# New orders at the beginning, at the attention's end and between the Fourier batches, with sums written in a row and queries scaled by ScalarE

## The diff under test

- Beginning: head 0's four blocks of high rows, brought by DMA before, are copied by ScalarE (`a1q`), VectorE (`a1k`, upper half) and GpSimd (`a1k`, lower half, and `a2q`). The low rows stay with DMA, one of them now issued by SyncE. The first sign bits and their scaling are done in two halves. The first two hash products and the scores of units 2 and 3 use banks 4 to 7, which the ring did not hold; the first hash of a later pair, the splits of heads 2 and 3 and their stacking come one or two steps later.
- Attention: the sums are written in a row (`take_sums`), and GpSimd's `scale_x` puts them in order of queries as it reads. The scaling of the queries goes from GpSimd (128 rows) to ScalarE (64 rows), which does it right before its cast.
- Attention's end: `gate_value`, `lo_gv` and `hi_gv` are defined earlier, with the same bodies. The first four gated values come before the last unit's sums in VectorE's order, the first three casts of them likewise in ScalarE's. The first two folds of batch 0 come earlier.
- Fourier part: the unfolding of the first three row tiles goes from VectorE to GpSimd and is placed among the folds; ScalarE's copies of them come before the second batch's spectra.

```diff
-HASH_1 = 3
+HASH_1 = 4
+FIRST_BANKS = {("first", 0): 4, ("first", 1): 6, ("s", 2): 4, ("s", 3): 6}
...
-    uses = [("first", 0), ("first", 1)]
+    uses = []
     for i in range(FIRST, UNITS):
-        if 0 <= i + S_LEAD < UNITS:
+        if 0 <= i + S_LEAD < UNITS and ("s", i + S_LEAD) not in FIRST_BANKS:
             uses.append(("s", i + S_LEAD))
...
+        def pair_bank(kind, i):
+            if (kind, i) in FIRST_BANKS:
+                return FIRST_BANKS[kind, i]
+            return 2 * (RING_AT[kind, i] % RING)
+
         def ring(kind, i):
 
-            bank = 2 * (RING_AT[kind, i] % RING)
+            bank = pair_bank(kind, i)
             return psum[:, bank:bank + 2, 0:HALF]
...
         def set_count(n):
 
-            return 128 * (n // SETS + 1) - (32 if n % SETS == 0 else 0)
+            return 128 * (n // SETS + 1) - (96 if n % SETS == 0 else 0)
...
-            def stack_hi(n):
-
-                s, hi = n % SETS, bits(qk_hi[n % 2][:, :])
+            def stack(n):
+
+                s, hi, lo = n % SETS, bits(qk_hi[n % 2][:, :]), bits(qk_lo[n % RAWS][:, :])
                 sp.wait_ge(qk_hi_ready, n + 1)
...
                 sp.dma_start(bits(a1k[s][0:D, :]), hi[D:P, :]).then_inc(set_loaded[s], 16)
                 sp.dma_start(bits(a1k[s][D:P, :]), hi[D:P, :]).then_inc(set_loaded[s], 16)
                 sp.dma_start(bits(a2q[s][0:D, :]), hi[0:D, :]).then_inc(set_loaded[s], 16)
-
-            def stack(n):
-
-                s, lo = n % SETS, bits(qk_lo[n % RAWS][:, :])
-                stack_hi(n)
                 low_qk_wait(sp, n)
...
             load_qk(0)
             sp.dma_start(proj_raw[:, :], proj).then_inc(proj_loaded, 16)
             load_qk(1)
-            stack_hi(0)
+            sp.dma_start(ident[:, :], ident_in).then_inc(ident_loaded, 16)
+            sp.wait_ge(first_lo, 1)
+            sp.dma_start(bits(a2k[0][0:D, :]), bits(qk_lo[0][D:P, :])).then_inc(set_loaded[0], 16)
+            stack(1)
             load_v(0)
-            sp.dma_start(ident[:, :], ident_in).then_inc(ident_loaded, 16)
+            stack_bits(1)
             load_qk(2)
             load_qk(3)
-            stack(1)
             load_v(1)
-            stack_bits(1)
             for m in range(2):
                 load_wa(m)
             sp.dma_start(conv_c[:, :], conv_w).then_inc(conv_loaded, 16)
...
-                if i % (2 * T) == 11 and 0 < pair + 2 < NPAIR and i > 0 or i == 1:
-                    stack(2 if i == 1 else 2 * (pair + 2))
+                if i % (2 * T) == 11 and 0 < pair + 2 < NPAIR and i > 0 or i == 2:
+                    stack(2 if i == 2 else 2 * (pair + 2))
                 if i % (2 * T) == 4 and 0 < pair + 1 < NPAIR:
                     stack_bits(2 * (pair + 1))
-                if i % (2 * T) == 5 and 1 < pair + 1 < NPAIR or i == 2:
+                if i % (2 * T) == 5 and 1 < pair + 1 < NPAIR or i == 3:
                     stack(2 * (pair + 1) + 1)
                 if i % (2 * T) == 6 and 0 < pair + 1 < NPAIR:
...
-            def scale_qk(n):
-
-                pool.wait_ge(qk_loaded[n % RAWS], 16 * (n // RAWS + 1))
-                pool.wait_ge(pen_loaded, 16)
-                pool.tensor_tensor(qk_raw[n % RAWS][:, :], qk_raw[n % RAWS][:, :], pencol[:, 1:2].to_broadcast([P, S]),
-                                   ALU.mult).then_inc(qk_scaled, 1)
...
-                pool.tensor_tensor(xT[rows, slot * S:(slot + 1) * S], sums[rows, :], rec_b[rows, :], ALU.mult).then_inc(x_ready, 1)
+                by_query = lambda ap: ap.rearrange("r (p t) -> r p t", t=T)
+                pool.tensor_tensor(by_query(xT[rows, slot * S:(slot + 1) * S]), sums[rows, :].rearrange("r (t p) -> r p t", t=T),
+                                   by_query(rec_b[rows, :]), ALU.mult).then_inc(x_ready, 1)
...
                 if i == FIRST:
-                    scale_qk(2)
-                    scale_qk(3)
-                if i % (2 * T) == 6 and 1 < pair + 2 < NPAIR:
-                    scale_qk(2 * (pair + 2))
-                if i % (2 * T) == 7 and 1 < pair + 2 < NPAIR:
-                    scale_qk(2 * (pair + 2) + 1)
-                if i % (2 * T) == 9 and 1 < pair + 2 < NPAIR or i == 0:
-                    lo_qk(2 if i == 0 else 2 * (pair + 2))
-                if i % (2 * T) == 11 and 1 < pair + 2 < NPAIR or i == 1:
-                    lo_qk(3 if i == 1 else 2 * (pair + 2) + 1)
+                    pool.wait_ge(qk_hi_ready, 1)
+                    for dst, rows in ((a1k, slice(D, P)), (a2q, slice(0, D))):
+                        pool.tensor_tensor(dst[0][rows, :], bits(qk_hi[0][rows, :]), ones[rows, 0:1].to_broadcast([D, S]),
+                                           ALU.mult).then_inc(first_rows, 1)
+                    pool.wait_ge(first_rows, 4)
+                if i % (2 * T) == 9 and 1 < pair + 2 < NPAIR or i == 2:
+                    lo_qk(2 if i == 2 else 2 * (pair + 2))
+                if i % (2 * T) == 11 and 1 < pair + 2 < NPAIR or i == 3:
+                    lo_qk(3 if i == 3 else 2 * (pair + 2) + 1)
...
+            def unfold_first(t):
+
+                pool.wait_ge(u_step, 2 * (t + 1))
+                up, down, twice = y[:, t * C + CH:(t + 1) * C], y[:, t * C:t * C + CH], un[:, t * C:(t + 1) * C]
+                pool.tensor_tensor(twice[:, 1:CH + 1], up, down, ALU.add).then_inc(unfold_step, 1)
+                pool.tensor_tensor(twice[:, C - 1:CH:-1], up[:, 0:CH - 1], down[:, 0:CH - 1], ALU.subtract).then_inc(unfold_step, 1)
+                pool.tensor_tensor(twice[:, 0:1], up[:, CH - 1:CH], down[:, CH - 1:CH], ALU.subtract).then_inc(unfold_step, 1)
+                pool.wait_ge(unfold_step, 3 * (t + 1))
+                pool.sem_inc(unfolded, 1)
...
             for b in range(B):
                 for k in range(T):
                     lo_fold(b, k)
+                    if b == 1 and k == 3:
+                        unfold_first(0)
+                        unfold_first(1)
+            unfold_first(2)
...
+                act.wait_ge(qk_loaded[n % RAWS], 16 * (n // RAWS + 1))
+                act.activation(qk_raw[n % RAWS][0:D, :], qk_raw[n % RAWS][0:D, :], ACT.Copy, scale=SCALE).then_inc(qk_scaled, 1)
                 act.wait_ge(qk_scaled, n - 1)
                 act.wait_ge(hashed, n // 2)
+                if n == 2:
+                    act.wait_ge(first_rows, 4)
                 act.wait_ge(set_loaded[(n - 2) % SETS], set_count(n - 2))
                 act.copy(qk_hi[n % 2][:, :], qk_raw[n % RAWS][:, :]).then_inc(qk_hi_ready, 1)
...
             def stack_first_lo():
 
-                lo = bits(qk_lo[0][:, :])
                 act.wait_ge(first_lo, 1)
-                act.dma_start(bits(a1q[0][D:P, :]), lo[0:D, :]).then_inc(set_loaded[0], 16)
-                act.dma_start(bits(a2k[0][0:D, :]), lo[D:P, :]).then_inc(set_loaded[0], 16)
+                act.dma_start(bits(a1q[0][D:P, :]), bits(qk_lo[0][0:D, :])).then_inc(set_loaded[0], 16)
 
             def first_scale_kbits():
 
-                act.wait_ge(first_ksign, 1)
-                act.activation(a2k[0][PEN:MX, :], bits(a2k[0][PEN:MX, :]), ACT.Copy, scale=BIG).then_inc(first_kbits, 1)
+                for half in range(2):
+                    cols = slice(half * HALF, (half + 1) * HALF)
+                    act.wait_ge(first_ksign, half + 1)
+                    act.activation(a2k[0][PEN:MX, cols], bits(a2k[0][PEN:MX, cols]), ACT.Copy, scale=BIG).then_inc(first_kbits, 1)
...
             hi_qk(0)
+            act.wait_ge(qk_hi_ready, 1)
+            act.copy(a1q[0][0:D, :], bits(qk_hi[0][0:D, :])).then_inc(first_rows, 1)
             hi_qk(1)
...
                 if i == UNITS + 2:
                     sigmoids(0)
+                    for m in range(CT - 1):
+                        hi_gv(0, m)
...
-                if i % (2 * T) == 8 and 1 < pair + 2 < NPAIR or i == -1:
-                    hi_qk(2 if i == -1 else 2 * (pair + 2))
-                if i % (2 * T) == 10 and 1 < pair + 2 < NPAIR or i == 0:
-                    hi_qk(3 if i == 0 else 2 * (pair + 2) + 1)
+                if i % (2 * T) == 8 and 1 < pair + 2 < NPAIR or i == 1:
+                    hi_qk(2 if i == 1 else 2 * (pair + 2))
+                if i % (2 * T) == 10 and 1 < pair + 2 < NPAIR or i == 2:
+                    hi_qk(3 if i == 2 else 2 * (pair + 2) + 1)
...
             def copy_u(r, t):
 
                 act.wait_ge(unfolded, HT * r + t + 1)
+                if isinstance(r, int) and r == 0:
+                    act.wait_ge(stats_ready, 2 * (t + 1))
...
-            for i in range(2 * CT):
+            for i in range(CT - 1, 2 * CT):
                 hi_gv(0, i)
...
+            hi_fold(0, 0)
+            hi_fold(0, 1)
             for i in range(2 * CT):
                 hi_gv(1, i)
-                if i < T:
-                    hi_fold(0, i)
+                if 2 + i < T:
+                    hi_fold(0, 2 + i)
...
             for chunk in range(3):
                 hi_w1(chunk)
+            for t in range(HT):
```

(106 more changed lines are left out.)

## What the kernel has to compute

```python
# 1. attention with hashed buckets: B, H, S, D = 2, 8, 768, 64
scale = 1.0 / np.sqrt(D)
q_bits = (np.einsum('bhsd,dk->bhsk', q, proj) > 0)      # 6 bits
k_bits = (np.einsum('bhsd,dk->bhsk', k, proj) > 0)
mask = q_bucket[:, :, :, None] == k_bucket[:, :, None, :]
scores = np.where(mask, scale * q @ k.T, -1e9)
attn = exp(scores - max) / (sum + 1e-09)
x = attn @ v                                            # then (B, S, H * D)
# 2. gated values: causal depthwise convolution of 5 taps
gate = sigmoid(conv(x, conv_w))
x = (gate * (x @ w_val)) @ w_out                        # 512 x 512 weights
# 3. Fourier mixing and feed-forward
mixed = real(fft(fft(x, axis=1), axis=2))
u = x + mixed
un = (u - mean(u)) / sqrt(var(u) + 1e-06)
out = u + relu(un @ w_ch1) @ w_ch2                      # hidden width 2048
```

## The kernel as it stood

| what | before |
|---|---|
| time, median of 3 runs | 670.6 us (669.3 to 675.94) |
| time of the profiled execution | 670.21 us |
| its span in the profile | 668.4 us |
| TensorE busy | 631.5 us (94%) |
| VectorE busy | 385.6 us (58%) |
| ScalarE busy | 308.7 us (46%) |
| GpSimd busy | 240.8 us (36%) |
| from 50 to 240 us: TensorE, VectorE busy | 179.62 and 169.77 us of 190 us |
| from 366 to 390 us: TensorE, VectorE busy | 17.73 and 17.49 us of 24 us |

### One profiled run, no edit

The page is one execution under the profiler, slowest core; times in us unless marked ns, Lnnn a source line. Parts: engine busy times, 40 slices in busy tenths (PEclk is TensorE's granted clock), DMA queues, the critical chain, the costliest instruction groups (busy, mean ns, idle before and its releaser), DMA issues.

```text
span 668.4 us, 10389 instructions
## 1 busy us (share of the span) xinstructions
PE 631.5 (94%) x3684; PEld 579.7 (87%) x3684; DVE 385.6 (58%) x613; ACT 308.7 (46%) x611; POOL 240.8 (36%) x262
## 2 busy tenths in 40 slices
PE   3899989899999999899999699999999999999997
PEld 3789989898898989889888599999999999999996
DVE  4578898999898989696756678222221222221112
ACT  4588868687777788454333543321111111111110
POOL 1544565757575468187534365320000000000000
PEclk9799999999999999999999799999999999999999
DMA  8936564655655431111050530001000100010001
GB/s 213 233 98 163 116 163 115 162 135 143 147 152 144 102 90 34 26 45 46 1 189 2 189 127 1 0 1 48 0 0 0 47 0 0 0 48 1 0 1 47
DMA packets 38730, 50.57 MB, mean 76 GB/s; under 512 B 18528, under 2 KB 22880, under 8 KB 38688
## 3 DMA queue, kind: packets, MB, share of 16 engines
q1 hardware_dynamic: 38528, 49.64, 28.0%
q10 hardware_dynamic: 160, 0.39, 0.2%
HBM read 25.00 MB, written 3.19 MB: 42 GB/s over the span
## 4 chain that ended last, share of the span: by engine, by line
PE 71%; DVE 14%; issue 6%; POOL 3%; ACT 3%; DMA 2%; SPq 1%; POOLq 0%; DVEq 0%; ACTq 0%
PE psum L1306 58%; PE psum L1381 4%; DVE neg_max L1011 4%; DVE gate L1054 3%; PE psum L1406 3%; PE psum L1400 2%; PE psum L1399 2%; DVE sums L1029 2%; ACT probs L753 1%; POOL qk_lo L609 1%; POOL xT L629 1%; DVE pb_lo L1017 1%; DVE pa_lo L1017 1%; PE psum L1529 1%; DMA a2q<-qk_hi 1%
## 5 line engine op out<-in xcount | busy, mean ns | idle before, releaser
L1275 DVE SCALAR_TENSOR_TENSOR h_lo<-psum,h_hi 128x384 fp32r<-128x384 f32 x64 | 35.7, 558 | 171.1 <-ACT h_hi L955 171.1
L955 ACT ACTIVATE h_hi<-psum 128x384 fp32r<-128x384 f32 x64 | 31.5, 491 | 177.2 <-PE psum L1306 177.2
L753 ACT ACTIVATE probs<-psum,neg_max 128x768 f32<-128x768 f32 x96 | 87.0, 907 | 26.2 <-DVE neg_max L1011 24.7
L1011 DVE TENSOR_REDUCE neg_max<-psum 128x1 f32<-128x770 f32 x96 | 91.1, 949 | 13.8 <-PE psum L1306 12.9
L1306 PE MATMUL psum<-a1k,a1q 128*128 128x384 f32 x192 | 79.1, 412 | 9.4 <-ACT probs L753 7.3
L1306 PE MATMUL psum<-unt_hi,w_hi 128*128 (+1 forms) x256 | 87.0, 340 | 0.0
L1306 PE MATMUL psum<-unt_lo,w_hi 128*128 (+1 forms) x256 | 86.2, 337 | 0.0
L1306 PE MATMUL psum<-unt_hi,w_lo 128*128 (+1 forms) x256 | 85.9, 336 | 0.0
L1306 PE MATMUL psum<-w_lo,h_hi 128*128 128x512 f32 x192 | 75.9, 395 | 0.0
L1306 PE MATMUL psum<-w_hi,h_lo 128*128 128x512 f32 x192 | 75.8, 395 | 0.0
L1306 PE MATMUL psum<-w_hi,h_hi 128*128 128x512 f32 x192 | 74.6, 389 | 0.0
(11 more groups left out here) (144 smaller groups left out, 1402.0 us busy)
## 6 DMA issues: line engine op xcount, KB each, us to landing
w_raw<-in_w SPq DMA_DIRECT2D x8, 1024.0 KB, 7.9
qk_raw<-in_qk SPq DMA_DIRECT2D x16, 384.0 KB, 5.4
a1k<-qk_hi SPq DMA_DIRECT2D x32, 192.0 KB, 3.3
a1q<-qk_hi SPq DMA_DIRECT2D x16, 192.0 KB, 2.8
a2q<-qk_hi SPq DMA_DIRECT2D x16, 192.0 KB, 3.5
v<-in_v SPq DMA_DIRECT2D x16, 192.0 KB, 4.1
rec_b<-rec_dram SPq DMA_DIRECT2D x16, 192.0 KB, 3.9
out<-y SPq DMA_DIRECT2D x12, 256.0 KB, 2.1
```

The lines of the kernel that those rows point to most:

```text
L753: act.activation(halves(probs[u % PBUF][:, :]), ring("s", u), ACT.Exp, bias=neg_max[:, col:col + 1], accum_out=den[:, col:col + 1]).then_i ...
L955: act.activation(h_hi[:, (j % 2) * HALF:(j % 2 + 1) * HALF], psum[:, j % 2, 0:HALF], ACT.Relu).then_inc(h_hi_ready, 1)
L1011: dve.tensor_reduce(neg_max[:, col:col + 1], psum[:, bank:bank + 2, 0:HALF + 1], AX.XY, ALU.max, negate=True).then_inc(max_done, 1)
L1275: dve.scalar_tensor_tensor(h_lo[:, half], psum[:, j % 2, 0:HALF], 0.0, bits(h_hi[:, half]), ALU.max, ALU.subtract).then_inc(h_lo_ready, 1)
```

## Forecast, written ahead of the run

It took TensorE (95% busy) and VectorE (89%) to fill the attention, with TensorE idle at the beginning and between Fourier batches. 4 + 3 - 1.5 + 2 + 4.5 = 12 us gained gave 658.6 us, range 651 to 666 (8 in 10).

## Timing with the edit

Run time went down by 1.4%.

| | before | after |
|---|---|---|
| median of 4 runs | 670.11 us (669.3 to 675.94) | 662.19 us (661.65 to 662.47) |
| ratio after to before | | 0.9863, 95% interval 0.9827 to 0.99 |
| span of the profiled execution | 668.4 us | 660.4 us |

The kernel is faster: by 1.2%, 7.9 us, going by the medians, and by 1.4%, some 9 us, going by the ratio, on which the slowest run before (675.94 us) weighs more. This text counts with the 7.9 us. The next fence has part 1 of the page of the kernel after, busy time by engine.

A forecast was written before the change was run, and what follows sets the result against it.

The forecast's parts named there:

- 4 us at the beginning: Beginning: first transposes start near 17 us instead of 21.30, through earlier sign bits and two more pairs of banks; 4 us gained.
- 1.5 in the attention: Attention: 3 us gained from sums written in a row, less 1.5 us lost to ScalarE's 14 scalings ahead of exponentials.
- 2 at its end: Attention's end: shorter TensorE waits for the first gated value and a low part; 2 us gained.
- 4.5 between the Fourier batches: Fourier part: unfolding on GpSimd and earlier cuts TensorE's 6.3 us wait for low spectra to about 2; 4.5 us gained.
- TensorE's two waits of 1.7 and 1.2 us: Attention's end: TensorE waits 1.7 us for the first gated value, 1.2 for a low part; basis of 2 us gained.
- The bits become the last condition, at about 10.8 us: Beginning: with high rows copied by three engines and sign bits in halves, first scores wait last for the bits, about 10.8 us.
- four units run without waiting for exponentials: Beginning: two more pairs of banks let four score units run without that wait, so transposes start near 17 us.
- a sum costs 0.63 us strided and 0.42 us in a row: Attention: shorter sum writes relieve VectorE of 10 us; of TensorE's 7.1 us wait for sums, 3 us come back.
- The strongest rival of the prediction: Attention: scalings delay exponentials by 12 us, strided reading eats the row's gain, other terms give 8; about 675 us, no chance given.

## Afterwards

### Why the prediction was right, and which of its terms were wrong

It said 12 us faster, 658.6 us with a range of 651 to 666, from 4 us at the beginning, 1.5 in the attention, 2 at its end and 4.5 between the Fourier batches. The kernel took 662.19 us, 7.9 us less than before (ratio 0.9863, 0.9827 to 0.99). Direction and range were right; the sum was half as large again as the gain. That the total stayed in the range is in part luck, since its terms missed in opposite directions: the Fourier part gave 2.5 us more than forecast, the attention's end 5 us less, the beginning and the attention 1.5 us less.

**The main cause is the Fourier part.** Put alone into the kernel before, it took 664.68 us (ratio 0.9906, 0.9874 to 0.9937), 5.5 of the 7.9 us; by the ratios it is seven tenths of the gain as well. VectorE's unfolding and ScalarE's copies of it stood between the casts of the second batch's spectra. With the unfolding on GpSimd, TensorE's wait for the low spectra fell from 6.3 to 1.1 us, and the stretch from the first product along the sequence to the first hidden product from 62.59 to 55.55 us, the same within 0.04 us in all seven kernels that have the change there (the changed one and the six of the experiments). The mechanism was as forecast; the term of 4.5 us was too small. It should have been 7.0: I left 2 us of waiting where 1.1 remain (5.2 us gained), and I forgot the clock. Before, the granted clock was 0.86 from 366 to 390 us, and the first nineteen products behind the second wait took 4.69 us (379.36 to 384.05 us); after the change they take 2.82 us (373.29 to 376.11 us). That is 1.9 us more, and 5.2 + 1.9 makes 7.1 of the 7.04 measured. The Trainium skill, "TensorE: Matmul & The Clock Gate", Part 1 on the clock gate, says that an idle array falls to 1.2 GHz and returns to 2.4 GHz once it is busy; by that rule, the trace agrees, with 0.86 granted in the 24 us that hold the two waits and 1.00 without them.

**The attention's end was forecast as 2 us gained and cost 3 us.** This is the step that failed. It reasoned from TensorE's two waits of 1.7 and 1.2 us, and took them for losses that carry through. They do not. GpSimd splits the Fourier tables for 32 us after its last scaling of sums and only then makes the low folds; VectorE's fifth fold waits for the first of them, and gated values stand behind it. So the first product along the sequence follows the last sums, not the first gated values. The change puts four gated values ahead of the last sums: the first output product comes 6.0 us earlier (284.44 in place of 290.45), yet GpSimd's last scaling starts 1.2 us later after the last transposes (15.8 in place of 14.6 us) and takes 2.25 in place of 1.84 us (the latter is the price of reading the row of sums, and so the attention's). From the last transposes to the first product along the sequence it is 66.93 us, 63.78 before. With the attention's end put back the stretch was 63.94 us and the kernel took 659.13 us. With half of the tables split in the 14 us in which GpSimd idles ahead of its last scaling, it took 656.59 us. The folds' places alone account for 0.5 us at most. Of the 3.15 us, 1.35 arise ahead of the first low fold (51.51 us after the last transposes in place of 50.16) and 1.80 behind it (15.42 us to the first product along the sequence in place of 13.62). With the folds alone put back, 1.0 us of the second part goes (14.39 us) and the first part stays (52.05 us). With the early gated values put back too, little of either is left (50.75 and 13.19 us), and the whole stretch is 2.5 us shorter than with the folds alone put back. That is more than the 1.6 us by which the table splitting starts later in the changed kernel; how the early gated values lengthen the part behind the first low fold is open.

**Beginning and attention were forecast as 5.5 us together and gave 4.05 us in the traces.** By the times they are worth 5.5 us: the Fourier part alone takes 664.68 us, and the changed kernel without its attention's end 659.13. How much the attention gave is not shown: from the seventh to the last pair of units the changed kernel needs 211.88 us, the kernel before 213.05, and the kernel with the Fourier part alone, whose attention is the old one, 211.76. The steps inside were not as forecast:

- "The bits become the last condition, at about 10.8 us" failed: the first scores started at 12.58 us (12.88 before). VectorE's low part of the first queries and keys took 2.31 us beside GpSimd's copies, 1.02 us without, and its own copy 1.71 us. What did hold was that four units run without waiting for exponentials; the first transposes came at 18.00 us in place of 21.09 (the forecast read 21.30 off the critical chain). The lead is 2.9 us at the seventh pair of units, where 4 were forecast.
- That a sum costs 0.63 us strided and 0.42 us in a row, and that this gives back part of the wait for sums, had the size right (0.420 us) and the cause wrong. With strided sums and ScalarE's scaling TensorE waits 0.5 us for sums; with sums in a row and GpSimd's scaling, 8.1 us. The wait belongs to GpSimd's scaling, and moving that to ScalarE raised the wait for exponentials from 3.4 to 6.0 us. Undone one at a time, the two gave 662.9 and 663.2 us, neither told apart from 662.19. The strongest rival of the prediction, exponentials late by the full 12 us of scaling, did not come about either.

### What to carry to other kernels

A wait of the busiest engine is worth its length only if the next point where engines meet is also set by that engine; look for the slowest other chain into that point (here GpSimd's 32 us of tables) and ask what starts it. An earlier start for one consumer is paid by whatever shared engine it is put in front of, so move work into an engine's idle time and not ahead of what opens a long chain. When a wait disappears with a change of several parts, undo the parts one by one before naming the cause.

### What the runs showed of the hardware

- VectorE and GpSimd slow each other in SBUF. At the beginning of the changed kernel, GpSimd's two equal copies took 1.46 and 2.06 us. A VectorE instruction with two SBUF inputs took 2.31 us in place of 1.02 us beside a GpSimd copy. A cast from SBUF to SBUF took 1.71 us; in the trace of the kernel with the attention's end put back VectorE came to it only after GpSimd's copies had ended, and it took 0.56 us, and GpSimd's second copy 1.53 us. Beside GpSimd's splits of weights, the scaling of a normalised tile (`un`, 128x512, one input) took 1.34 us on average for three after the change and 0.53 us before. The Trainium skill, "GPSIMD Engine Reference", section "Key points", says that the two share SBUF interfaces and collide where VectorE has two SBUF inputs or a two-port mode; the trace agrees for the first of the three, which has two SBUF inputs. In which mode the cast and the scaling run, no trace names; they are slowed all the same.
- GpSimd read the sums with a stride of 128 elements in 2.24 us, and in a row in 1.83 us, 22% more. VectorE wrote them with a stride of 6 elements in 0.633 us and in a row in 0.420 us, 51% more.
- The granted clock of a window can miss a slow stretch. From 15 to 25 us the profile of the kernel with the Fourier part alone says 1.00, but its 384-column products start 0.32 us apart, as they do in the kernel before, whose windows there say 0.50; at full clock they start 0.17 to 0.18 us apart.
